# Four semaphores in place of two for the loads of an expert's split weights

**Profiler page.** The page is one execution under the profiler, slowest core; times in us unless marked ns, Lnnn a source line. Parts: engine busy times, 40 slices in busy tenths (PEclk is TensorE's granted clock), DMA queues, the critical chain, the costliest instruction groups (busy, mean ns, idle before and its releaser), DMA issues. The chain is left out here.

```text
span 1783.2 us, 30325 instructions
## 1 busy us (share of the span) xinstructions
PE 1719.3 (96%) x9347; PEld 1440.6 (81%) x9348; DVE 1156.8 (65%) x2000; ACT 756.7 (42%) x1744; POOL 453.9 (25%) x578
## 2 busy tenths in 40 slices
PE   7999999996999999999999999999899999999996
PEld 6888888884788887888878888878678888888785
DVE  5888888885777877777777877777533233232232
ACT  5777777773444443444444444433211111111121
POOL 2222222222333232323232323320211121221211
PEclk9999999998999999999999999999899999999998
DMA  4444344433444453535354545332261115113800
GB/s 161 142 142 159 128 158 145 138 116 113 179 168 165 144 182 129 183 135 188 136 171 142 180 139 189 137 113 95 78 231 36 47 43 220 47 36 131 324 32 17
DMA packets 82829, 241.55 MB, mean 135 GB/s; under 512 B 16065, under 2 KB 16450, under 8 KB 77392
## 3 DMA queue, kind: packets, MB, share of 16 engines
q1 hardware_dynamic: 72400, 212.29, 34.4%
q0 software_dynamic: 10368, 28.53, 4.8%
HBM read 144.28 MB, written 98.65 MB: 136 GB/s over the span
## 5 line engine op out<-in xcount | busy, mean ns | idle before, releaser
L904 PE MATMUL ps_y<-weights,g_hi 128*128 128x512 f32 x1152 | 358.1, 392 | 11.6 <-DVE g_lo L1181 11.5
L798 POOL TENSOR_TENSOR e_split<-e_split 128x512 fp32r<-128x512 f32 x128 | 165.1, 1290 | 455.6 <-ACT e_split L1009 455.6
L904 PEld LDWEIGHTS ps_y<-weights,g_hi 128*128 128x128 f32 x1152 | 217.0, 189 | 59.9 <-DVE g_lo L1181 15.0
L1003 ACT ACTIVATE angle<-angle,half_pi 128x512 f32<-128x512 f32 x144 | 104.5, 725 | 303.9 <-DVE angle L1201 303.9
L904 PE MATMUL ps_y<-weights,g_lo 128*128 128x512 f32 x576 | 225.5, 392 | 0.0
L891 PE MATMUL ps_h<-x_hi,weights 128*128 128x512 f32 x640 | 213.9, 396 | 9.2 <-DVE x_lo L1167 9.2
L1491 PE MATMUL ps_out<-weights,t_hi 128*128 (+1 forms) x624 | 197.9, 398 | 2.0 <-DVE t_lo L1679 2.0
L891 PE MATMUL ps_h<-x_odd,weights 128*128 128x512 f32 x768 | 187.4, 393 | 0.0
L1475 PE MATMUL ps_hid<-weights,r_hi 128*128 (+1 forms) x624 | 172.5, 399 | 5.6 <-DMA weights<-expert_weights_split 3.7
L1189 DVE TENSOR_SCALAR turns<-turns 128x512 f32<-128x512 f32 x144 | 72.4, 503 | 144.8 <-ACT turns L991 133.5
L891 PEld LDWEIGHTS ps_h<-x_odd,weights 128*128 128x128 f32 x768 | 142.4, 188 | 29.0
(11 more groups left out here) (218 smaller groups left out, 3074.8 us busy)
## 6 DMA issues: line engine op xcount, KB each, us to landing
expert_weights_split<-e_split SPq DMA_DIRECT2D x128, 512.0 KB, 2.7
weights<-expert_weights_split SPq DMA_DIRECT2D x40, 1024.0 KB, 6.3
e_split<-in_moe_w SPq DMA_DIRECT2D x128, 256.0 KB, 2.7
vv<-in_v_pad SPq DMA_DIRECT2D x32, 640.0 KB, 3.9
x_rows<-place SPq DMA_DIRECT2D x11, 1024.0 KB, 5.4
place<-in_qk_t SPq DMA_DIRECT2D x16, 576.0 KB, 5.8
qk<-in_qk_t SPq DMA_DIRECT2D x16, 576.0 KB, 6.1
x_transposed<-room POOLq DMA_DIRECT2D x32, 288.0 KB, 5.6
```

The source lines that it names most:

```text
L798: nc.gpsimd.tensor_tensor(e_split[f % 2][:, 1, :], e_split[f % 2][:, 1, :].bitcast(F32), e_split[f % 2][:, 0, :].bitcast(F32), ALU.subtrac ...
L904: ins = nc.tensor.matmul(ps_y[j][:, :], x, wout_s[:, f, s, :], start=(f == 0 and n == 0), stop=(f == FT - 1 and n == 2))
L1003: nc.scalar.activation(angle[f % 2][:, :], angle[f % 2][:, :], ACT.Sin, bias=half_pi[:, 0:1], scale=-1.0).then_inc(cos_done, 1)
```

**Starting point.**

- median of three runs: 1782.19 us
- the profiled execution's own time: 1784.82 us
- its span: 1783.2 us
- TensorE matmul busy, share of the span: 1719.3 us, 96%
- mean granted TensorE clock: 0.987
- loads of split weights (1024 KB each): 40, median 6.3 us from issue to landing
- the same, share of the chain that ended last: 2%

**Computes.**

```python
x = attention(q, k, v, w_phi)              # (4608, 512)
h = x @ w_in                               # (4608, 2048)
x = (h * np.cos(h)) @ w_out                # (4608, 512)
logits = x @ w_gate + modality_bias[modality_id]
e_idx = np.argmax(logits, axis=1)
for e in range(E):                         # E = 8
    mask = e_idx == e
    h = np.maximum(x[mask] @ w1[e], 0.0)   # 512 -> 1024
    out[mask] = gate_w[mask, None] * (h @ w2[e])
```

**Change tried.** The eight parts of an expert use four semaphores in turn in place of two. Part n waits for part n-4 instead of part n-2, so up to four parts are under way. TensorE waits for four semaphores, each at half the former count, before an up product and before a down product.

```diff
-        w_ready = [new_sem(f"w_ready{i}") for i in range(2)]
+        w_ready = [new_sem(f"w_ready{i}") for i in range(4)]
         PARTS = 8
 
         def load_part(sp, j, source, n):
 
-            wait(sp, w_ready[n % 2], 16 * (PARTS // 2 * j + n // 2))
+            wait(sp, w_ready[n % 4], 16 * (PARTS // 4 * j + n // 4))
             at = n * (PIECES // PARTS)
             sp.dma_start(w_all[:, j % 2, at:at + PIECES // PARTS, :, :].rearrange("p k s f -> p (k s f)").bitcast(F32),
-                         source[:, at * 1024:(at + PIECES // PARTS) * 1024]).then_inc(w_ready[n % 2], 16)
+                         source[:, at * 1024:(at + PIECES // PARTS) * 1024]).then_inc(w_ready[n % 4], 16)
...
                             for ready in w_ready:
-                                pe.wait_ge(ready, 8 * PARTS * e + 4 * PARTS)
+                                pe.wait_ge(ready, 4 * PARTS * e + 2 * PARTS)
...
                             for ready in w_ready:
-                                pe.wait_ge(ready, 8 * PARTS * e_down + 8 * PARTS)
+                                pe.wait_ge(ready, 4 * PARTS * e_down + 4 * PARTS)
```

**Effect.** The kernel needs nearly the same time, 0.33% more.

The changed kernel takes 1787.42 us (median of 20 runs, 1785.80 to 1791.44) against 1781.22 us for the kernel before (20 runs, 1779.77 to 1786.41). The ratio is 1.0033, with a 95% interval of 1.0027 to 1.0039: about 6 us slower. The profiled execution took 1787.99 us, with a span of 1786.3 us.

What follows compares the result with a forecast made beforehand. The prediction took TensorE to set the end in the experts' stage, with gains bounded by its 3.7 us of waits for split weights. Its sum was 1782.2 - 1.0, about 1781 us, range 1777.0 to 1786.0 us.

Steps and rivals of the forecast that it cites:

- its waits for split weights: Experts' stage: TensorE's two waits for split weights, 3.7 us out of 1782, bound what the change can give back.
- one of the two waits: Step to the second expert: TensorE also waited 1.0 us for gathered rows there; wait owed to the gather, counted as nothing.
- a later expert: Expert after one with too few tiles to hide a load: wait 1.9 us at most, expected gain perhaps 1 us.
- Its strongest way to a slower kernel: Second expert: gather lands behind two more parts, about 6.8 us, TensorE stands still, 1789 us; slower by over 0.3%: 0.07.
- TensorE's two further waits: In front of each product: small instructions expected to run ahead of the matmuls; no size given.

**Why the prediction was wrong.**

The prediction was 1781.0 us in a range of 1777 to 1786 us, no change, with a chance of 0.07 for a loss of over 0.3%. The kernel took 1787.4 us against 1781.2 us, 6.2 us or 0.33% more.

The main cause: the load of the second expert's weights, four parts deep, runs beside the gather of the fourth tile's rows and delays it. The gather took 8.1 us in the changed kernel, against 4.2 and 5.2 us in two traces of the kernel before, and TensorE paused 3.8 us for it. Then its clock was at 0.50, and 24 matmuls took 7.9 us in place of 5.7. Together the fifth tile's up product starts 5.2 and 6.6 us later than in the two traces of the kernel before, and no further time is lost behind it. With that one load put back to two parts in flight, and everything else of the change kept, the kernel took 1783.9 us against 1782.5 us for the kernel before, no measurable difference; with that load alone four deep, and the later ones put back, it took 1787.6 us.

Not all of the longer matmuls is owed to the gather. With the one load put back, the gather took 4.4 us, TensorE did not wait for it, and the 24 matmuls still took 7.4 us. So the delayed gather accounts for a start about 4 us later (40.6 to 41.1 us after the first up product in the three kernels with that load four deep beside the gather, 36.5 to 37.0 us in the three others with four semaphores) and for 0.5 to 0.7 us of the matmuls. The other 1.6 us came in every trace with four semaphores and no useless matmuls; what it costs in the time is not clear of noise.

Step by step:

- The prediction took TensorE to set the end in the experts' stage, and the gain to be bounded by its waits for split weights, 3.7 us. Nothing speaks against this as a bound on the gain. But it bounded one side only: what the deeper loads could take from other transfers had no term in the sum.
- It read one of the two waits as owed to the gather and counted nothing for it. This is the step that failed. The reading was right in that TensorE waited there for the rows of the tile, and not for weights; of the two pauses, the 1.8 us for rounding and subtracting stayed even where the gather came in time, and the one for the gather itself went from 0 and 1.0 us to 3.8 us. It was dropped as untouched by the change, when a wait for another transfer on the same engines is just what the change touches. The up product behind it started 2.9 us later than in the first trace of the kernel before and 4.3 us later than in the second.
- It placed this wait at the step to the second expert, and that was wrong. The pause is at the fourth tile, the first one gathered from the sorted list and still a tile of the first expert. That expert has 15 tiles; in the kernel before the second expert's first up product starts at 1465 us, about 140 us after its load has landed. So that load had no deadline near, and hurrying it could gain nothing.
- It expected perhaps 1 us at a later expert, since the engines hardly idle during loads (shares of 0.95 and 0.98). The step there went from 14.5 to 13.2 us, a gain of the forecast size in that pair of traces. Yet a second trace of the kernel before has 13.3 us there with two parts in flight, and the kernel with only the second expert's load four deep has 13.2 us, so no gain is shown. The rates during loads, 414 and 422 GB/s in place of 358 and 375, do not show one either: the second trace of the kernel before has 393 GB/s.
- Its strongest way to a slower kernel was that the gather lands behind two more parts, 6.8 us, for 1789 us. This mechanism was the right one, and any loss over 0.3% had a chance of 0.07. That 1789 us lies near the measured 1787.4 us is in part luck, since the size is made up otherwise: about 3 to 4 us of later landing, and 2.2 us of clock, which the prediction did not have. With useless matmuls put into the pauses, the gather was nearly as late (7.3 us), the 24 matmuls took 5.75 us, and the kernel took 1784.3 us.
- It expected TensorE's two further waits to run ahead of the matmuls. In the steady run of tiles they do, the tiles follow each other every 12.3 us in both kernels. At the fourth tile, where TensorE waits for its operand, they do not: from the end of the subtraction to the first up matmul 0.41 and 0.45 us passed in two traces of the kernel before, and 0.56 to 0.59 us in all six with four semaphores. With four semaphores and every load two deep the kernel took 1784.5 us against 1783.2 us, an interval that includes no difference, so what those waits cost in the time stays open.

**What to carry to other kernels.**

A high share of busy DMA engines says nothing of what deepening a bulk load does to a small transfer beside it that someone waits for. Before more of a load is put in flight, ask when it is needed (here about 140 us later) and which short gathers are issued while it runs; holding the load until the gather was in brought the gather to 3.5 us and the time back to that of the kernel before (ratio 0.9999, 0.9987 to 1.0012). A wait that the profile names after a transfer should be checked against the program: if that data is not needed for another eleven tiles, as here, the wait belongs to something else.

**What the runs showed of the hardware.**

Depth on one queue delayed a transfer on another. The same gather took 3.5 us with no load beside it, 4.2 to 5.2 us with two parts of 1 MB in flight (four traces), and 7.3 to 8.1 us with four (three traces). The Trainium skill, in "DMA: Bandwidth & Descriptors", section "Queues, rings and completion order", says that each DMA engine takes turns between the queues that have work, a packet at a time. By that alone four parts in one queue would not weigh more than two as long as both keep it filled; the runs show that they do weigh more, at a DMA share of 0.95 and 0.99 with two and 1.02 with four, and what makes the difference was not tried.

The clock reacted to short pauses. At the fourth tile it stayed at 1.00 in both traces of the kernel before, with a last pause of 1.77 and 1.80 us, and fell below 1.00 in all three traces of kernels with four semaphores in which the gather took 3.5 to 4.4 us, with a last pause of 1.92 to 1.95 us; there the 24 matmuls took 7.3 to 7.4 us. In the first trace of the kernel before TensorE had also paused 0.96 us just ahead of the transposes, and the clock stayed at 1.00 all the same. Whether those 0.1 us decide or chance does is open. The Trainium skill, in "TensorE: Matmul & The Clock Gate", section "What's actually happening", says that the array's clock is cut when TensorE has been idle and released by activity; the run with useless matmuls in the pauses, with a granted clock of 1.00 in the pauses and behind them, agrees.
